# Short key chunks filled to 128 rows, and products of zeros on TensorE before the first weights

## The diff under test

The keys' buffer gets 64 more columns that hold zeros, so that the last chunk of every pair of heads can be transposed as 128 tokens: for the first three pairs its second half is the beginning of the next pair, for the last pair the zeros. Rows 64 to 127 of the last chunk of `vb` are zeroed once, so they add nothing to the sums. Transposes, evictions and the products of `kv` then all have 128 rows. The zeroing is done by VectorE ahead of its first split. On TensorE, 20 products of a zeroed 128 x 128 tile with itself go into a bank not yet in use, ahead of the first wait for weights.

```diff
@@ -32,6 +32,7 @@
     NU = NG * NPB
     PAIR_TILES = 2 * TT
     EPS = 1e-9
+    WARM = 20
     CHUNKS = (S + P - 1) // P
     FULL = S // P
     REST = S - FULL * P
@@ -64,12 +65,12 @@
 
     vb = [at(f"vb{i}", [P, CHUNKS, DM], F32, AT + 16384 + i * 10240) for i in range(2)]
     kx = at("kx", [P, CHUNKS, DM], F32, AT + 36864)
-    kT = [at(f"kT{i}", [P, PAIRS, S], F32, AT + 47104 + i * 9216) for i in range(2)]
+    kT = [at(f"kT{i}", [P, PAIRS * S + P - REST], F32, AT + 47104 + i * 9472) for i in range(2)]
     QB_AT = [AT, AT + 6144, AT + 71680]
     qb = [at(f"qb{i}", [P, TT, H, D], F32, QB_AT[i]) for i in range(3)]
     kvbd = [at(f"kvbd{i}", [P, PAIRS, P], F32, AT + 12288 + i * 2048) for i in range(2)]
     qT = [at(f"qT{i}", [P, PAIRS, TB], F32, AT + 77824 + i * 6144) for i in range(2)]
-    SMALL = AT + 65536
+    SMALL = AT + 66048
     kneg = [at(f"kneg{i}", [P, PAIRS], F32, SMALL + i * 32) for i in range(2)]
     dens = [at(f"dens{i}", [P, PAIRS], F32, SMALL + 64 + i * 32) for i in range(2)]
     rden = [at(f"rden{i}", [P, PAIRS], F32, SMALL + 128 + i * 32) for i in range(2)]
@@ -80,6 +81,7 @@
     EX = SM + 1408
     U2 = EX + 640
     W12_AT = [U2, U2 + 8192] + [AT + 40960 + i * 8192 for i in range(KF - 2)]
+    warm = at("warm", [P, P], F32, U2)
     w12 = [at(f"w12_{m}", [P, 2, 2, KD, P], F32R, W12_AT[m]) for m in range(KF)]
     g = at("g", [P, KF, 2, TB], F32R, AT + 16384)
 
@@ -119,7 +121,7 @@
         stage_in = [sem(f"stage_in{i}") for i in range(2)]
         probs_in, stored = sem("probs_in"), sem("stored")
 
-        ident0, ident_ready, kvbd_zeroed = sem("ident0"), sem("ident_ready"), sem("kvbd_zeroed")
+        ident0, ident_ready, kvbd_zeroed, rest_zeroed, warm_zeroed = sem("ident0"), sem("ident_ready"), sem("kvbd_zeroed"), sem("rest_zeroed"), sem("warm_zeroed")
         wout_in = [sem(f"wout_in{j}") for j in range(KF // 2)]
         pchain = sem("pchain")
 
@@ -227,7 +229,7 @@
             def keys(b):
                 if b >= 2:
                     sp.wait_ge(kt_ready, CHUNKS * (b - 1))
-                sp.dma_start(kT[b % 2][:], k[b]).then_inc(k_in[b % 2], 16)
+                sp.dma_start(kT[b % 2][:, 0:PAIRS * S], k[b]).then_inc(k_in[b % 2], 16)
 
             def queries(i):
                 if i >= 3:
@@ -435,17 +437,17 @@
                 if b >= 2:
                     act.wait_ge(den_added, b - 1)
                 for gp in range(PAIRS):
-                    last = nc.scalar.activation(kT[b % 2][:, gp, :], kT[b % 2][:, gp, :], ACT.Exp,
+                    row = kT[b % 2][:, gp * S:(gp + 1) * S]
+                    last = nc.scalar.activation(row, row, ACT.Exp,
                                                 bias=kneg[b % 2][:, gp:gp + 1], accum_out=dens[b % 2][:, gp:gp + 1])
                 last.then_inc(k_exp, 1)
 
             def key_rows(b, c):
 
-                rows = P if c < FULL else REST
                 act.wait_ge(kt_ready, CHUNKS * b + c + 1)
                 if b and c == 0:
                     act.wait_ge(kv_ready, b)
-                nc.scalar.activation(kx[0:rows, c, :], KT_BANKS[(CHUNKS * b + c) % 2][0:rows, :], ACT.Copy).then_inc(kx_act, 1)
+                nc.scalar.activation(kx[:, c, :], KT_BANKS[(CHUNKS * b + c) % 2], ACT.Copy).then_inc(kx_act, 1)
 
             def exp_q(i):
                 act.wait_ge(q_shifted, i + 1)
@@ -674,7 +676,7 @@
                 dve.wait_ge(k_in[b % 2], 16 * (b // 2 + 1))
                 if b >= 2:
                     dve.wait_ge(k_exp, b - 1)
-                nc.vector.tensor_reduce(out=kneg[b % 2][:], in_=kT[b % 2][:], op=ALU.max, axis=AX.X,
+                nc.vector.tensor_reduce(out=kneg[b % 2][:], in_=kT[b % 2][:, 0:PAIRS * S].rearrange("p (g s) -> p g s", g=PAIRS), op=ALU.max, axis=AX.X,
                                         negate=True).then_inc(kneg_ready, 1)
 
             def key_rows(b, c):
@@ -754,6 +756,10 @@
                     nc.vector.tensor_tensor(xy[LO][:, i, d, :], bank[4 + d][:, 0:TB], xy[HI][:, i, d, :].bitcast(F32),
                                             ALU.subtract).then_inc(y_split, 1)
 
+            nc.vector.memset(warm[:], 0.0).then_inc(warm_zeroed, 1)
+            for i in range(2):
+                nc.vector.memset(kT[i][:, PAIRS * S:], 0.0).then_inc(rest_zeroed, 1)
+                nc.vector.memset(vb[i][REST:P, FULL, :], 0.0).then_inc(rest_zeroed, 1)
             w3t_part(0)
             w_out(0)
             w_out(1)
@@ -1039,14 +1045,13 @@
 
                 for c in range(c0, c1):
                     n = CHUNKS * b + c
-                    rows = P if c < FULL else REST
                     if c == 0:
                         pe.wait_ge(k_exp, b + 1)
                     if n >= 2:
                         pe.wait_ge(*kx_evicted(n - 2))
                     for gp in range(PAIRS):
-                        last = nc.tensor.transpose(KT_BANKS[n % 2][0:rows, gp * P:(gp + 1) * P],
-                                                   kT[b % 2][:, gp, c * P:c * P + rows], ident[:])
+                        o = gp * S + c * P
+                        last = nc.tensor.transpose(KT_BANKS[n % 2][:, gp * P:(gp + 1) * P], kT[b % 2][:, o:o + P], ident[:])
                     last.then_inc(kt_ready, 1)
 
             def kv(b, g0, g1):
@@ -1059,9 +1064,9 @@
                         pe.wait_ge(kv_scaled, b)
                 for gp in range(g0, g1):
                     for c in range(CHUNKS):
-                        rows = P if c < FULL else REST
-                        last = nc.tensor.matmul(KV_BANK[:, gp * P:(gp + 1) * P], kx[0:rows, c, gp * P:(gp + 1) * P],
-                                                vb[b % 2][0:rows, c, gp * P:(gp + 1) * P], start=c == 0, stop=c == CHUNKS - 1)
+                        pair = slice(gp * P, (gp + 1) * P)
+                        last = nc.tensor.matmul(KV_BANK[:, pair], kx[:, c, pair], vb[b % 2][:, c, pair],
+                                                start=c == 0, stop=c == CHUNKS - 1)
                     if gp == PAIRS - 1:
                         last.then_inc(kv_ready, 1)
 
@@ -1108,7 +1113,11 @@
                         if c == KF - 1:
                             last.then_inc(y_ready, 1)
 
+            pe.wait_ge(warm_zeroed, 1)
+            for _ in range(WARM):
+                nc.tensor.matmul(RING[2][:, 0:P], warm[:], warm[:], start=True, stop=True)
             pe.wait_ge(ident_ready, 1)
+            pe.wait_ge(rest_zeroed, 4)
             w_part(0, 0, 3)
             w_part(1, 0, 2)
             w_part(0, 3, 4)
```

## The computation

```python
def _attn_ref(q, k, v):                 # q, k, v: (4, 8, 576, 64)
    q_s = q - np.max(q, axis=-1, keepdims=True)
    q_s = np.exp(q_s)
    q_s = q_s / (np.sum(q_s, axis=-1, keepdims=True) + 1e-09)
    k_s = k - np.max(k, axis=2, keepdims=True)
    k_s = np.exp(k_s)
    k_s = k_s / (np.sum(k_s, axis=2, keepdims=True) + 1e-09)
    kv = np.einsum('bhsd,bhse->bhde', k_s, v)
    return np.einsum('bhsd,bhde->bhse', q_s, kv).astype(np.float32)

def _moe_ref(x, w1, w2, w3, w_out):     # x: (2304, 512), inner size 1024
    a = x @ w1
    b = x @ w2
    h = a * b @ w3
    return (h @ w_out).astype(np.float32)

def _moe2_ref(x, domain_probs, w1, w2): # 4 experts, 512 -> 1024 -> 512
    p = domain_probs / (domain_probs.sum(-1, keepdims=True) + 1e-09)
    out = np.zeros((N, D), dtype=np.float32)
    for e in range(E):
        h = np.maximum(x @ w1[e], 0.0)
        out += p[:, e:e + 1] * (h @ w2[e])
    return out.astype(np.float32)
```

## The kernel as it stood

| what | value |
|---|---|
| time, median of 3 | 1175.49 us |
| the profiled execution's own time | 1177.04 us |
| its span | 1175.2 us |
| mean granted clock of TensorE | 0.995 |
| TensorE (PE) busy | 1152.9 us (98%) |
| VectorE (DVE) busy | 586.4 us (50%) |
| ScalarE (ACT) busy | 291.1 us (25%) |
| GpSimd (POOL) busy | 285.1 us (24%) |
| DMA | 46.55 MB, mean 40 GB/s |
| chain that ended last | PE 93%, DVE 4%, ACT 2% |
| PE busy, 20 to 30 us | 7.71 us, granted clock 0.83 |
| PE and DVE busy, 60 to 80 us | 20.00 us and 17.58 us |
| PE busy, 80 to 120 us | 38.73 us |

### One profiled run, no edit

One profiled execution on the slowest core, in us unless ns is written; L12 is line 12 of the kernel. 1 busy time (PEld: TensorE's weight loads), 2 busy tenths in 40 slices (PEclk: granted clock), 3 DMA queues, 4 the chain that ended last, 5 costly groups with the idle time before them and its releaser, 6 DMA issues.

```text
span 1175.2 us, 15731 instructions
## 1 busy us (share of the span) xinstructions
PE 1152.9 (98%) x6040; PEld 1062.1 (90%) x6040; DVE 586.4 (50%) x877; ACT 291.1 (25%) x588; POOL 285.1 (24%) x352
## 2 busy tenths in 40 slices
PE   6999999999999989999999999999999999999998
PEld 4878999999999978999998999999998999999997
DVE  5786422212121675555555555555555555555555
ACT  4464412112121232221112222221211222222211
POOL 0465100000002222242232422422323224224210
PEclk9999999999999989999999999999999999999999
DMA  6652200000000100010100100100001001001012
GB/s 257 241 211 81 90 1 1 0 0 0 0 0 0 36 0 19 18 37 0 36 18 18 36 18 18 36 5 31 20 15 36 18 18 36 18 18 36 1 54 108
DMA packets 12588, 46.55 MB, mean 40 GB/s; under 512 B 1552, under 2 KB 1552, under 8 KB 11536
## 3 DMA queue, kind: packets, MB, share of 16 engines
q1 hardware_dynamic: 12560, 46.18, 10.9%
HBM read 41.46 MB, written 4.72 MB: 39 GB/s over the span
## 4 chain that ended last, share of the span: by engine, by line
PE 93%; DVE 4%; ACT 2%; issue 1%; DMA 0%; POOL 0%; SPq 0%; DVEq 0%
PE b_ring L1019 9%; PE b_ring L1020 9%; PE b_ring L1018 9%; PE b_w L1018 7%; PE b_w L1020 7%; PE b_w L1019 7%; PE b_kv L1020 5%; PE b_kv L1019 5%; PE b_kv L1018 5%; PE b_w3t L1018 5%; PE b_w3t L1019 5%; PE b_w3t L1020 5%; PE b_kmax L1018 4%; PE b_kmax L1020 4%; PE b_kmax L1019 4%; PE b_kv L1063 1%
## 5 line engine op out<-in xcount | busy, mean ns | idle before, releaser
L979 DVE SCALAR_TENSOR_TENSOR acc<-b_ring,pg,acc 128x512 f32<-128x512 f32 x180 | 135.1, 751 | 109.5 <-PE b_ring L1020 109.5
L1019 PE MATMUL b_ring<-u,hT 128*128 128x512 f32 x384 | 149.7, 390 | 0.0
L1020 PE MATMUL b_ring<-u,hT 128*128 128x512 f32 x384 | 149.6, 389 | 0.0
L1018 PE MATMUL b_ring<-u,hT 128*128 128x512 f32 x384 | 149.4, 389 | 0.0
L595 ACT ACTIVATE hT<-b_w 128x384 fp32r<-128x384 f32 x72 | 35.4, 492 | 449.5 <-DVE b_w L957 445.3
L380 POOL TENSOR_SCALAR uf<-stage 128x256 fp32r<-128x256 f32 x48 | 19.6, 408 | 332.7 <-PE b_w L1020 216.7
L979 DVE SCALAR_TENSOR_TENSOR acc<-b_kv,pg,acc 128x512 f32<-128x512 f32 x90 | 67.5, 751 | 59.7 <-PE b_kv L1020 59.6
L1019 PEld LDWEIGHTS b_ring<-u,hT 128*128 128x128 f32 x384 | 72.1, 188 | 15.6
L1018 PEld LDWEIGHTS b_ring<-u,hT 128*128 128x128 f32 x384 | 72.1, 188 | 15.4
L1020 PEld LDWEIGHTS b_ring<-u,hT 128*128 128x128 f32 x384 | 72.1, 188 | 15.1
L1020 PE MATMUL b_kv<-u,hT 128*128 128x512 f32 x192 | 75.5, 393 | 0.0
(11 more groups left out here) (182 smaller groups left out, 2751.5 us busy)
## 6 DMA issues: line engine op xcount, KB each, us to landing
stage<-in_exp_w SPq DMA_DIRECT2D x32, 512.0 KB, 3.3
kT<-in_k SPq DMA_DIRECT2D x4, 1152.0 KB, 7.9
qb<-in_q SPq DMA_DIRECT2D x6, 768.0 KB, 5.2
out<-acc SPq DMA_DIRECT2D x18, 256.0 KB, 2.0
stage<-in_moe_w3t SPq DMA_DIRECT2D x8, 512.0 KB, 4.7
vb<-in_v SPq DMA_DIRECT2D x4, 1024.0 KB, 6.4
stage<-in_moe_w SPq DMA_DIRECT2D x8, 512.0 KB, 3.7
wraw<-in_moe_w_out SPq DMA_DIRECT2D x4, 512.0 KB, 6.3
```

The source lines that it names most:

```text
L979: nc.vector.scalar_tensor_tensor(acc[:, tile, :], O_BANK[t % TT], scale, acc[:, tile, :], ALU.mult, ALU.add).then_inc(acc_added, 1)
L1018: nc.tensor.matmul(ps, w_hi_, x_hi_, start=start, stop=False, skip_group_check=onto)
L1019: nc.tensor.matmul(ps, w_hi_, x_lo_, start=False, stop=False, skip_group_check=onto)
L1020: return nc.tensor.matmul(ps, w_lo_, x_hi_, start=False, stop=stop, skip_group_check=onto)
```

## A guess before measuring

TensorE, busy 98% of the span, was taken to end the kernel. Start 2.7 us plus kv products 5.8 us gave 8.5, less 1 us for waits: 7.5 us, so 1168.0 us, 8 in 10 within 1165.8 to 1170.8.

## On the chip

About level: a run takes 0.41% less time than it did.

The changed kernel takes 1169.99 us, the median of 6 runs (1168.16 to 1171.68), the kernel before 1174.89 us (1174.44 to 1175.65, 6 runs): a ratio of 0.9959, 95% interval 0.9946 to 0.9972.

The account below looks back on a forecast made before the run.

Parts of the forecast that it names:

- The kv products: TensorE's kv batches: filling 64-row products to 128 rows cuts a batch from 5.82 to 4.4 us, 5.8 us over four.
- The rival, that loading weights sets the pace: kv products bound by loading weights, not short rows; part of the other side, about 1176.5 us; chance of slower 0.02.
- The key transposes: Short key transposes on TensorE, already at 0.11 us each, gain nothing from the filling.
- That the saving of all four batches reaches the end, but for 1 us of waiting: In the first 110 us, time taken off TensorE should mostly reach the end: 5.8 us over four kv batches.
- I take 1 us off: Faster TensorE waits more for ScalarE's eviction near 84 us and VectorE between 40 and 80 us: 1 us off the saving.
- The first 13 real products save 2.7 us: At the start, zeros keep TensorE busy, so 13 products avoid the lower clock and save 0.209 us each, 2.7 us.
- So does the low clock behind it: Behind TensorE's 2.3 us wait for the VectorE split, the low clock moves along with the wait and stays.
- The 2.3 us wait: TensorE's wait for the VectorE split stays 2.3 us, as its chain begins with TensorE's own product and moves along.
- The memsets and the end of the zeros: Memsets fall before VectorE's first work; zeros, about 7 us from about 1 us, end just before the weights come.

## Review

### Why the prediction came near, and where its steps were off

1168.0 us was forecast (1165.8 to 1170.8), 1169.99 us measured: faster as forecast and inside the range. But 7.5 us less were forecast, from the 1175.49 us of the times before, and 4.9 us came, from 1174.89 us as timed beside the changed kernel. The main cause of the 4.9 us is the filling to 128 rows: alone it takes 3.1 us off (1175.12 to 1172.01), and the products of zeros alone take 1.5 us off (1175.12 to 1173.61); together that is 4.6. Against the forecast the filling misses 1.7 us (4.8 us with the 1 us taken off) and the zeros 1.2 us (2.7). That the time itself came as near as 2.0 us is in part luck: the kernel before was 0.6 us faster beside the changed one than in the times from which the forecast started.

**The kv products: right, and shown.** The forecast blamed the change between 128 and 64 rows and put a filled batch at 4.4 us instead of 5.82. It measured 4.46. With the short products kept but put together at the end of a batch, three changes of row count less, a batch took 4.66 us: 0.39 us for each change there and back. The rival, that loading weights sets the pace, falls, since as many weights were loaded. The Trainium skill, in TensorEngine Tiling (Array Packing), Key Properties, says that a change of tiling mode drains TensorE. The 0.39 us agree with it if products of 64 and of 128 rows count as two modes; that the engine drains is not seen in a trace. The key transposes gained nothing, as forecast: their 64-column form took 0.44 us per chunk, like the full one.

**That the saving of all four batches reaches the end, but for 1 us of waiting: three do, one does not.** The forecast counted 5.8 us. A batch is 1.4 us shorter on TensorE, but the second lies in a stretch where TensorE does not set the end. From the first attention products to the return from the wait for the eviction it was 25.63 us before and 25.64 after. The chain there runs through the query work of three engines, a key maximum on VectorE and the last batch's exponentials on ScalarE, behind which a ready eviction stood in ScalarE's order. With that eviction put first, the kernel took 1167.30 us, 2.7 us less than the changed one; in its trace the wait is gone and the clock stayed up.

**"I take 1 us off": the mis-sized term.** This 1 us stood for the longer waits, and it named the right one. The wait for ScalarE's eviction grew from 1.3 to 2.1 us and one of 0.3 us came up: 1.2 us together, which is most of the second batch's lost saving and no further cost. What was left out is the clock. In the trace of before the 1.3 us wait did not bring it down; behind the 2.1 us wait it fell in three of the four traces that have it, and cost 1.6 us in the changed kernel's trace. With products of the identity in that wait, TensorE idle for 0.33 us only, the products behind stayed at 0.23 us each. That kernel's median, 1170.32 us, shows no gain over the 1170.54 us of the changed one beside it; its trace has another fall, behind the wait at 22 us. Between two traces that both have that other fall, the filled wait saved the 1.6 us (62.44 us against 64.05 from there to the third batch). Sum of the filling, from its own trace and by the distance between starts: 1.58 + 1.49 + 1.59 us for the first, third and fourth batch, nothing for the second, less 1.58 us where the clock falls: 3.1 us, and 3.1 us were measured.

**"The first 13 real products save 2.7 us": mechanism right, size wrong.** Zeros lift the clock: from the first weight on products were 0.23 us apart. But 13 products at the low clock belong to one execution, the profiled one, which took 1177.04 us where the median is 1174.89. In the two other traces of a head without zeros, of kernels that start the same way, 10 and 8 products ran at the low clock, and TensorE came back from its next wait at 24.10 and 23.78 us where the profiled execution before had 24.75. With the zeros alone it came back at 22.58 us: 1.2 to 1.5 us sooner than the two, and 1.5 us is what it measured at the end. The Trainium skill, TensorE: Matmul & The Clock Gate, What's actually happening, says that the number of products at the low clock differs between runs of the same kernel, and gives 6, 11 and 14 as an example. The three traces without zeros agree, with 8, 10 and 13.

**"So does the low clock behind it" stay: wrong as a fixed cost.** The 2.3 us wait stayed, as forecast, because its chain starts at a product that moved too. The low clock behind it was in the profiled execution of before (8 products at 0.43 us) and not in that of the changed kernel, and it came back in a second trace of the changed kernel, which took 1172.19 us. It belongs to some executions, changed or not.

**The memsets and the end of the zeros: right.** VectorE's memsets lie before its first split, and the zeros end at 7.44 us with the first weight used at 8.70. The margin is thin: in a second trace of the changed kernel they ran until the first weight was used, at 8.48 us, and still delayed nothing (8.65 us without them).

### What to carry to other kernels

Fill a short last chunk with zeros when its products alternate with full ones on TensorE: the change of row count, not the arithmetic, is the cost (0.39 us there and back here), and putting the short ones together gets most of it as well where the order of the sums allows it, which it did not here: the values changed. Before a saving is counted on a busy engine, follow the chain through its stretch: an engine that is nearly full can still not be the one that sets the end, and the blocker may be a ready piece of work behind a waiting one in another engine's fixed order. If a wait on such an engine is about to grow, price the clock behind it too: 1.6 us here, more than the wait's own growth. Read a term that hangs on the clock from several executions, and compare the profiled execution's own time with the median first.

### What was not expected of the hardware

Whether a short wait costs the clock is not fixed. There are eight traces: the kernel before, the changed kernel twice, and five variants. TensorE waited 2.3 us at about 22 us in each, and the clock fell behind it in three. A wait of 2.1 us near 80 us brought it down in three of four; one of 1.3 us in none of two; the wait of 5.2 us near 415 us in all eight. Each fall near 22 and 80 us cost 1.5 to 1.6 us. What decides between executions was not tested.

Single times follow this: the changed kernel's runs lie near 1168.2, 1170.0 and 1171.6 us, steps about as large as one fall. A trace with one fall besides the common one near 415 us took 1169.92 us and a trace with two took 1172.19. For the 1168 us runs no trace exists, but the mean granted clock of each run goes the same way: 0.997 in the runs of 1168 us, 0.996 near 1170 and 0.994 near 1172.
